# The last slots of each layer nested in one another, so that the first unused one ends the layer

## The chip, the cores and the metric

The kernel runs on one core of one Trainium2 chip. The metric is device time in microseconds; the figure of a kernel is the median of its runs. Engines are named PE (TensorE), PEld (its weight loads), DVE, ACT, POOL (GpSimd) and SP; a name with a q behind it (PEldq, POOLq) is that engine's instruction queue, where branches, register operations and semaphore operations run.

## The reference, cut to what matters

A linear attention with complex decay over 4 x 8 heads of 768 steps gives 3072 tokens of 384 numbers. Two mixture-of-experts layers follow; this is the first, and the second differs by a bias on the logits that hangs on the token's modality:

```
logits = x @ w_gate                       # 3072 x 384 times 384 x 8
expert_idx = argmax(logits); gate_w = softmax(logits)[expert_idx]
for e in range(8):
    xe = x[expert_idx == e]
    h = maximum(xe @ w1[e], 0.0)          # 384 -> 1024
    out[expert_idx == e] = gate_w * (h @ w2[e])   # 1024 -> 384
```

All is float32. How many tokens an expert gets is known only when the kernel runs.

## The kernel before, in words

The attention and the first routing come first. Then `expert_layers` runs both layers in one block, each engine with its own program. The tokens of a layer are sorted by expert into slots of 128 rows. 3072 tokens fill 24 slots; since each expert's last slot may be partly empty there are up to 31 (`NSLOT`). `Route.order` writes a table `expert` with one word per slot, read from the end of the sorted list: the number of the slot's expert in the order of use, or 16 more where the slot is past the last one in use.

`slots` (L1314) makes the program of a layer L (0 or 1) for every engine. It writes the slots in three stretches: the first ones one by one, then a loop whose body holds four (`DEEP`), then the rest one by one; `STATIC[L]` has the bounds, (0, 20) and (8, 28). For every slot, `one` reads the slot's word into a register (L1319, `value_load`), and asks whether it is 16 or more (L1324, `If(e >> 4)`). If so the engine does `unused`, which only waits for the slot before and moves the semaphores on as a used slot would; if not, it does `slot`. Only the first 8 slots of layer 1 are not asked.

`slot` is, on PE: transpose the next slot's rows (L1582), then a second question on the weights' buffer (`If(e & 1)`, L1613) with the whole body, `products`, written twice, once per buffer: 24 products into `ps_h` (L1594) and 8 into `ps_y` (L1603). ACT copies the transposed rows and applies Relu. DVE scales by the gate (L1498), and in layer 0 also makes the next layer's logits (L1504). POOL gathers the rows of the slot after the next two (L1400) and scatters this slot's results (L1415) by indirect DMA. SP loads the next expert's weights when `slot_done` says that a buffer is free, and at the end waits for the last scatter. `hook` puts pieces of the next routing between slots.

Between the layers PE, ACT and DVE make up one more slot's counts (L1641 to L1645 on PE), so that layer 1 starts at count 32. The block ends with a DRAIN on each engine and a barrier (shown under L1345).

Of the kernel before, what the change touches and what calls it, by code (L numbers as in the profile page):

```python
# [13 lines left out]
P = 128  # L14
# [1230 lines left out]
WHOLE = 8  # L1245
# [3 lines left out]
def expert_layers(nc, x_dram, w1s, w2s, weights, tables, const, w_gate, bias):  # L1249
# [16 lines left out]
    w1_sb, w2_sb, w_loaded = weights["w1"], weights["w2"], weights["loaded"]  # L1266
    STATIC = ((0, 20), (WHOLE, 28))
    with ExitStack() as ctx:
# [44 lines left out]

        def slots(eng, L, slot, unused, hook):  # L1314

            first, last = STATIC[L]

            def one(n, i, j):
                e = eng.value_load(tab(L, n)["expert"][0:1, bass.ds(n, 1)], min_val=0, max_val=4 * E)  # L1319
                if isinstance(n, int) and n < (0, WHOLE)[L]:  # L1320
                    slot(L, n, i, j, e)
                else:
                    ahead = not isinstance(n, int) or n + 1 < NSLOT
                    with eng.If(e >> 4):  # L1324
                        if unused is not None:
                            unused(L, n, ahead)
                    with eng.Else():
                        slot(L, n, i, j, e)

            for n in range(first):  # L1330
                hook(L, n)
                one(n, n // DEEP, n % DEEP)
            if first == WHOLE:
                hook(L, first)
            with eng.Fori(first // DEEP, last // DEEP) as i:
                for j in range(DEEP):
                    one(i * DEEP + j, i, j)
            for n in range(last, NSLOT):
                hook(L, n)
                one(n, n // DEEP, n % DEEP)  # L1340

        def until(j, n):
            return 16 * len(range(j, n, DEEP))

        with nc.Block() as block:  # L1345
# [46 lines left out]
            def _(pool):  # L1392
# [46 lines left out]
                for L in range(2):  # L1439
                    slots(pool, L, slot, None, hook)  # L1440

            @block.scalar
            def _(act):
# [20 lines left out]
                def unused(L, n, ahead):  # L1464
# [5 lines left out]
                    act.sem_inc(h_act, NB)  # L1470

                def hook(L, n):
                    if (L, n) == (0, 24):
# [6 lines left out]
                for L in range(2):  # L1480
                    if L == 1:
                        act.wait_ge(t_copied, count(NSLOT - 1, credit=2))
                        act.sem_inc(t_copied, 1)
                        act.sem_inc(h_act, NB)
                        act.wait_ge(ready, 1)
                    copy_turned(L, 0, 0)
                    slots(act, L, slot, unused, hook)

            @block.vector
            def _(dve):  # L1490
# [22 lines left out]
                def unused(L, n, ahead):  # L1513
                    dve.wait_ge(y_ready, count(n - 1 + BASE[L], credit=2))
                    dve.sem_inc(y_ready, 1)
                    if L == 0:
                        dve.wait_ge(logit_made, count(n - 1, credit=2))
                        dve.sem_inc(logit_made, 1)

                def hook(L, n):  # L1520
# [45 lines left out]
                for L in range(2):  # L1566
                    if L == 1:
                        dve.wait_ge(y_ready, count(NSLOT - 1, credit=2))
                        dve.sem_inc(y_ready, 1)
                    slots(dve, L, slot, unused, hook)  # L1570

            @block.tensor
            def _(pe):
# [44 lines left out]
                def unused(L, n, ahead):  # L1618
# [6 lines left out]
                    pe.sem_inc(slot_done, 1)  # L1625

                def hook(L, n):
                    if (L, n) == (0, 24):
# [10 lines left out]
                for L in range(2):  # L1639
                    if L == 1:  # L1640
                        pe.wait_ge(turned, count(NSLOT - 1, credit=2))  # L1641
                        pe.wait_ge(slot_done, count(NSLOT - 1, credit=2))
                        pe.sem_inc(turned, 1)
                        pe.sem_inc(h_done, NB)  # L1644
                        pe.sem_inc(slot_done, 1)  # L1645
                        pe.wait_ge(ready, 1)
                    turn(L, 0, 0, 0)
                    slots(pe, L, slot, unused, hook)

# [59 lines left out]
```

## Time and profile before

| | us |
|---|---|
| runs before (3): median, lowest, highest | 982.54, 979.85, 983.95 |
| the profiled execution: its own time | 982.93 |
| its span, first to last instruction | 981.2 |
| PE busy in the span | 861.2 (88%) |
| layer 0, from PE's first products to its last | 351.9 to 672.7 |
| layer 1, from PE's first products to its last | 684.5 to 964.8 |

In this profile the scale of DVE runs 54 times (29 in layer 0 and 25 in layer 1, by the two scatters of POOL), so 2 slots of layer 0 and 6 of layer 1 are unused. The busy table does not count branches, register and semaphore operations. These are seen only in the view of one source line, under the queue names.

### The profile page before, as it was taken

The numbers are of one execution on the slowest core, as the hardware profiler recorded it, in microseconds if no ns is written. First come the engines' busy times: TensorE is split into PE (matmuls) and PEld (weight loads), VectorE is DVE, ScalarE is ACT, GpSimd is POOL, SyncE is SP. The second block draws the span as 40 slices with busy tenths as digits, with TensorE's granted clock in tenths as the row PEclk, the third lists the DMA queues.
The fourth block names the chain that finished last, engine by engine and source line by source line (L and its number), as shares of the span: only waits on it lengthen the run. The fifth ranks groups of instructions, "written<-read, shape, count | busy, mean of one in ns | idle before, by whom it ended". The sixth has DMA issues, their size and how long they took to land. (4 is left out here: it accounts for less than half of the span.)

```text
span 981.2 us, 18210 instructions
## 1 busy us (share of the span) xinstructions
PE 861.2 (88%) x6096; PEld 713.1 (73%) x6097; DVE 436.9 (45%) x1075; ACT 296.8 (30%) x472; POOL 302.5 (31%) x338
## 2 busy tenths in 40 slices
PE   1369999987996379999999999995999999999993
PEld 0248888887796368788778877884888877887782
DVE  7677587795743834344334434864181000000000
ACT  6956786876331011111111111111111111111110
POOL 6563746547100123223222322151112222222220
PEclk9998999999898679999999999997999999999997
DMA  9144454723031773241404414054001141014410
GB/s 283 38 129 105 113 122 114 192 53 72 21 86 34 264 276 120 97 154 40 161 32 153 167 41 157 18 182 166 22 17 47 42 171 33 32 40 168 156 34 21
DMA packets 124704, 102.41 MB, mean 104 GB/s; under 512 B 94892, under 2 KB 114388, under 8 KB 124496
## 3 DMA queue, kind: packets, MB, share of 16 engines
q1 hardware_dynamic: 117392, 80.27, 27.1%
q0 software_dynamic: 7232, 21.05, 6.5%
q8 instruction: 53, 0.87, 0.4%
q14 instruction: 27, 0.22, 0.1%
HBM read 82.42 MB, written 20.05 MB: 104 GB/s over the span
## 5 line engine op out<-in xcount | busy, mean ns | idle before, releaser
L1594 PE MATMUL e_ps_h<-e_x_t,all_w 128*128 128x128 f32 x2592 | 301.4, 277 | 3.8 <-issue 3.8
L1594 PEld LDWEIGHTS e_ps_h<-e_x_t,all_w 128*128 128x128 f32 x2592 | 296.7, 194 | 4.5 <-issue 4.5
L1603 PE MATMUL e_ps_y<-all_w,e_h 128*128 128x384 f32 x864 | 287.6, 486 | 0.0
L1603 PEld LDWEIGHTS e_ps_y<-all_w,e_h 128*128 128x128 f32 x864 | 160.0, 190 | 100.1
L1498 DVE TENSOR_SCALAR e_y<-e_ps_y,all_t_gate 128x384 f32<-128x384 f32 x54 | 33.4, 618 | 394.3 <-PE e_ps_y L1603 391.6
L1461 ACT ACTIVATE e_h<-e_ps_h 128x512 f32<-128x512 f32 x108 | 64.6, 598 | 238.5 <-PE e_ps_h L1594 238.5
L1450 ACT COPY e_x_t<-e_ps_x 128x384 f32<-128x384 f32 x56 | 26.8, 479 | 312.0 <-PE e_ps_x L1582 312.0
L1504 DVE SCALAR_TENSOR_TENSOR e_terms<-e_y,e_wg 128x384 f32<-128x384 f32 x232 | 113.6, 555 | 2.8
L1415 POOL DMA_INDIRECT x_dram<-e_y,e_to x29 | 35.2, 1213 | 193.8 <-DVE e_y L1498 192.9
L1415 POOL DMA_INDIRECT out_dram<-e_y,e_to x25 | 25.5, 1018 | 196.3 <-DVE e_y L1498 187.2
L1400 POOL DMA_INDIRECT e_x<-x_dram,e_of x59 | 63.1, 1070 | 48.4 <-POOL e_of L1396 48.4
L731 PE MATMUL at_ps_s<-at_q_t,at_k_t 96*128 96x128 f32 x384 | 52.4, 281 | 6.0 <-DVE at_scores L606 3.8
L731 PEld LDWEIGHTS at_ps_s<-at_q_t,at_k_t 96*128 96x128 f32 x384 | 47.7, 196 | 7.8 <-issue 6.6
L1582 PEld LDWEIGHTS e_ps_x<-all_ident,e_x 128*128 128x128 f32 x168 | 22.2, 146 | 34.1 <-issue 16.0
L753 PE MATMUL at_ps_s<-at_tot_l,at_suffix 128*128 128x384 f32 x24 | 13.1, 636 | 36.7 <-POOL at_tot_l L301 36.6
L1582 PE MATMUL e_ps_x<-all_ident,e_x 128*128 128x128 f32 x168 | 29.1, 284 | 17.5 <-DMA e_x<-x_dram,e_of 10.2
L459 ACT COPY at_k_t<-at_ps_t 96x512 f32<-96x512 f32 x48 | 27.9, 581 | 45.6 <-PE at_ps_t L744 45.6
L790 PE MATMUL at_ps_y<-at_scores,at_vs 128*64 128x128 f32 x384 | 36.7, 278 | 3.7 <-issue 3.7
L719 PE MATMUL at_ps_u<-at_vb,at_k_hat 128*96 128x96 f32 x384 | 38.8, 265 | 0.0
L287 POOL TENSOR_TENSOR at_wb<-at_wb,at_re 128x768 f32<-128x768 f32 x12 | 24.0, 2016 | 45.0 <-ACT at_wb L403 45.0
L719 PEld LDWEIGHTS at_ps_u<-at_vb,at_k_hat 128*96 128x96 f32 x384 | 37.6, 181 | 0.0
L301 POOL TENSOR_TENSOR at_tot_l<-at_ls 128x768 f32<-128x768 f32 x12 | 31.5, 2639 | 17.7 <-DVE at_ls L538 17.7
(231 smaller groups left out, 993.3 us busy)
## 6 DMA issues: line engine op xcount, KB each, us to landing
all_w<-in_moe_w_dram SPq DMA_DIRECT2D x26, 1536.0 KB, 10.0
at_re<-in_a_re_dram SPq DMA_DIRECT2D x12, 384.0 KB, 3.7
at_im<-in_a_im_dram SPq DMA_DIRECT2D x12, 384.0 KB, 4.3
at_q<-in_q_dram SPq DMA_DIRECT2D x12, 384.0 KB, 4.8
at_k<-in_k_dram SPq DMA_DIRECT2D x12, 384.0 KB, 5.1
at_vb<-in_v_dram SPq DMA_DIRECT2D x24, 192.0 KB, 3.4
at_vs<-in_v_dram SPq DMA_DIRECT2D x48, 96.0 KB, 3.1
x_dram<-at_x SPq DMA_DIRECT2D x48, 96.0 KB, 2.2
```

The lines of the kernel that those rows point to most:

```text
L301: nc.gpsimd.tensor_tensor(tot_l[:, n % 2], both[0], both[1], ALU.add).then_inc(tot_made, 1)
L719: last = nc.tensor.matmul(ps_u[0:R, at:at + R], k_hat[:, r, h, j].rearrange("p z d -> p (z d)"), vb[:, n % 2, :, h, j * D:(j + 1) * D], st ...
L731: last = nc.tensor.matmul(ps_s[i % 2][:, h * P:(h + 1) * P], k_t[:, n % 2, half * HP + h, at], q_t[:, n % 2, half * HP + h, at], start=Tru ...
L790: last = nc.tensor.matmul(ps_y[h % 2 * HALF:(h % 2 + 1) * HALF, pair * P:(pair + 1) * P], vs[:, n % 2, c, h], scores[:, c, h], start=True, ...
L1400: pool.indirect_dma_start(x[L][:, j], None, x_dram[L], bass.IndirectOffsetOnAxis(ap=of[L][:, j:j + 1], axis=0), bounds_check=bound).then_i ...
L1415: pool.indirect_dma_start(x_dram[L + 1], bass.IndirectOffsetOnAxis(ap=to[L][:, j:j + 1], axis=0), y[L][:, j], None, bounds_check=bound, oo ...
L1461: nc.scalar.activation(h[:, b * FB:(b + 1) * FB].rearrange("p c t -> p (c t)"), ps_h[b][:], ACT.Relu).then_inc(h_act, 1)
L1498: nc.vector.tensor_scalar(y[L][:, j], ps_y[j % 2][:, 0:DO], tab(L, n)["gate"][:, bass.ds(n, 1)], None, ALU.mult).then_inc(y_ready, 1)
L1504: last = nc.vector.scalar_tensor_tensor(out=terms[:, k], in0=y[L][:, j], scalar=1.0, in1=wg[:, k], op0=ALU.mult, op1=ALU.mult, accum_out=e ...
L1582: last = nc.tensor.transpose(ps_x[j % 2][:, c * P:(c + 1) * P], x[L][:, j, c * P:(c + 1) * P], const["ident"][:])
L1594: last = nc.tensor.matmul(ps_h[f // FB][:, f % FB * P:(f % FB + 1) * P], w1_sb[:, b, c, f * P:(f + 1) * P], x_t[:, j % 2, c], start=(c == ...
L1603: last = nc.tensor.matmul(ps_y[j % 2][:, 0:DO], h[:, f], w2_sb[:, b, f], start=(f == 0), stop=(f == FC - 1))
```

## The change

The first 24 slots of a layer are no longer asked on any engine. The loop of layer 1 ends at slot 24 instead of 28. From slot `NEST[L]` on (28 in layer 0, 24 in layer 1) the slots are written by `rest`: the question on slot n stands inside the used branch of slot n - 1, and the word of slot n + 1 is read at the head of slot n instead of behind it. The unused branch holds, in layer 0, a new function `over(n)` on PE, ACT and DVE, which waits once for the last used slot and moves each semaphore on by what all slots from n to 31 would have added; the extra slot between the layers is part of it. In layer 1, and on POOL in both, it holds nothing.

```
-    STATIC = ((0, 20), (WHOLE, 28))
+    STATIC = ((0, 20), (WHOLE, 24))
+    NEST = (28, 24)
...
-                if isinstance(n, int) and n < (0, WHOLE)[L]:
+                if not isinstance(n, int) or n < N // P:
                     slot(L, n, i, j, e)
...
-            for n in range(last, NSLOT):
+            for n in range(last, NEST[L]):
                 hook(L, n)
                 one(n, n // DEEP, n % DEEP)
+
+            def rest(n, e):
+                with eng.If(e >> 4):
+                    if over is not None and L == 0:
+                        over(n)
+                with eng.Else():
+                    if n + 1 < NSLOT:
+                        following = eng.value_load(tab(L, n + 1)["expert"][0:1, bass.ds(n + 1, 1)],
+                                                   min_val=0, max_val=4 * E)
+                    slot(L, n, n // DEEP, n % DEEP, e)
+                    if n + 1 < NSLOT:
+                        rest(n + 1, following)
+                    elif over is not None and L == 0:
+                        over(NSLOT)
+
+            rest(NEST[L], eng.value_load(tab(L, NEST[L])["expert"][0:1, bass.ds(NEST[L], 1)],
+                                         min_val=0, max_val=4 * E))
...
+                def over(n):
+                    pe.wait_ge(turned, count(min(n, NSLOT - 1), credit=2))
+                    pe.wait_ge(slot_done, count(n - 1, credit=2))
+                    pe.sem_inc(turned, max(NSLOT - n, 1))
+                    pe.sem_inc(h_done, NB * (BASE[1] - n))
+                    pe.sem_inc(slot_done, BASE[1] - n)
...
                 for L in range(2):
                     if L == 1:
-                        pe.wait_ge(turned, count(NSLOT - 1, credit=2))
-                        pe.wait_ge(slot_done, count(NSLOT - 1, credit=2))
-                        pe.sem_inc(turned, 1)
-                        pe.sem_inc(h_done, NB)
-                        pe.sem_inc(slot_done, 1)
                         pe.wait_ge(ready, 1)
```

How the instructions stand, first on PE, in layer 1, from the end of the loop. Before, this is the loop's end and slot 28 (then 29 and 30 follow in the same form). ISA and REGISTER_ALU belong to the reading of the word and to the question.

```order
L1335 COMPARE_AND_BRANCH
L1319 TENSOR_LOAD all_t2_expert
L1319 ISA x2
L1324 REGISTER_ALU
L1324 COMPARE_AND_BRANCH
L1324 UNCONDITIONAL_BRANCH
L1582 MATMUL e_ps_x1<-all_ident,e_x1 128x128 x3
L1613 REGISTER_ALU
L1613 COMPARE_AND_BRANCH
```

Of the change, the same place on PE, where slot 24 begins:

```order
L1336 COMPARE_AND_BRANCH
L1357 TENSOR_LOAD all_t2_expert
L1357 ISA x2
L1344 REGISTER_ALU
L1344 COMPARE_AND_BRANCH
L1344 UNCONDITIONAL_BRANCH
L1349 TENSOR_LOAD all_t2_expert
L1349 ISA x2
L1607 MATMUL e_ps_x1<-all_ident,e_x1 128x128 x3
L1638 REGISTER_ALU
L1638 COMPARE_AND_BRANCH
```

The read of slot 25 has moved ahead of slot 24's work; and where L1324's branch led past one slot, L1344's leads past all slots up to 30.

Second, PE at the layers' boundary, the end of the last slot of layer 0 and the first of layer 1. Before (the semaphore operations of L1643 to L1645 are not listed):

```order
L1603 MATMUL e_ps_y0<-all_w2,e_h 128x384 x8
L1615 UNCONDITIONAL_BRANCH
L1582 MATMUL e_ps_x0<-all_ident,e_x1 128x128 x3
L1319 TENSOR_LOAD all_t1_expert
L1319 ISA x2
```

Of the change:

```order
L1628 MATMUL e_ps_y0<-all_w2,e_h 128x384 x8
L1640 UNCONDITIONAL_BRANCH
L1347 UNCONDITIONAL_BRANCH
L1607 MATMUL e_ps_x0<-all_ident,e_x1 128x128 x3
L1320 TENSOR_LOAD all_t1_expert
L1320 ISA x2
```

Layer 1 still stands right behind the code of slot 30; what has moved is from where it is reached: from slot 29's unused branch directly, over the code of slots 29 and 30.

Third, POOL at the end of its program, the last two slots of the change; before, each slot read its own word (L1319) at its head, behind the scatter of the one before.

```order
L1344 REGISTER_ALU
L1344 COMPARE_AND_BRANCH
L1344 UNCONDITIONAL_BRANCH
L1349 TENSOR_LOAD all_t2_expert
L1349 ISA x2
L1427 COPY e_to1<-all_t2_to 128x1
L1433 DMA out_0_dram<-e_y1,e_to1 3072x384
L1344 REGISTER_ALU
L1344 COMPARE_AND_BRANCH
L1344 UNCONDITIONAL_BRANCH
L1427 COPY e_to1<-all_t2_to 128x1
L1433 DMA out_0_dram<-e_y1,e_to1 3072x384
```

Behind the scatter stands now only the question, no read.

## Rows read from the trace of the kernel before

**Rows 1.** Windows: stretch, its us, busy us and count by engine, clock, DMA share, GB/s.

```profile
372.00:664.00 292.00, 292.00 (x1819) 234.49 (x1818) 144.91 (x537) 44.28 (x80) 84.91 (x113) 1.00 0.32 111
686.00:960.00 274.00, 274.00 (x1717) 221.77 (x1717) 37.52 (x93) 41.25 (x75) 59.72 (x96) 1.00 0.20 69
```

**Rows 2.** Line L1324 (the question), 600 to 665 us, counts and ns min/median/max.

```profile
L1324 POOLq COMPARE_BRANCH  x6: 45/45/45, 604.3 to 663.7; - x6
...
L1324 PEldq COMPARE_BRANCH  x5: 218/232/237, 609.6 to 658.4; - x5
```

**Rows 3.** Chain that ended last, 960 us to the end: start us, us, what.

```profile
959.91 4.85 PE e_ps_y L1603 x15
...
964.97 0.63 DVE e_y L1498
...
966.56 0.88 POOL out_dram L1415
```

**Rows 4.** Line L1345 (end of the block), from 960 us.

```profile
L1345 POOLq EVENT_SEMAPHORE  x2: 17/17/17, 981.0 to 981.1; - x2
L1345 ACTq DRAIN  x1: 14/14/14, 966.3 to 966.3; - x1
L1345 SPq DRAIN  x1: 7/7/7, 969.4 to 969.4; - x1
L1345 POOLq DRAIN  x1: 9310/9310/9310, 971.7 to 971.7; - x1
L1345 DVEq DRAIN  x1: 17/17/17, 972.2 to 972.2; - x1
L1345 PEldq DRAIN  x1: 15/15/15, 977.6 to 977.6; - x1
```

**Rows 5.** Line L1415 (the scatter), from 960 us, and its landing.

```profile
L1415 POOL DMA_INDIRECT out_dram<-e_y,e_to x1: 1018/1018/1018, 966.4 to 966.4; - x1
...
DMA to landing us min/median/max: 2.5/2.5/2.5
```

**Rows 6.** Line L1206, 326 to 345 us: POOL's DRAIN ahead of the expert layers.

```profile
L1206 POOLq DRAIN  x1: 2274/2274/2274, 326.9 to 326.9; - x1
```

**Rows 7.** Line L1324, 965 to 970 and 970 to 972 us, then around 972.6 and 975.6.

```profile
L1324 POOLq COMPARE_BRANCH  x8: 34/38/40, 966.9 to 969.9; - x8
L1324 PEldq COMPARE_BRANCH  x5: 76/169/177, 965.2 to 969.0; - x5
...
L1324 PEldq COMPARE_BRANCH  x3: 70/76/287, 970.2 to 972.0; - x3
...
L1324 PEldq COMPARE_BRANCH  x1: 1852/1852/1852, 972.6 to 972.6; - x1
...
L1324 PEldq COMPARE_BRANCH  x1: 1847/1847/1847, 975.6 to 975.6; - x1
```

**Rows 8.** DMA queue of instruction code, 971 to 979 us: packets, MB.

```profile
q8 instruction: 3, 0.05, 2.4%
```

**Rows 9.** PE at 672 to 680 us: line L1623 (wait for slot 28), then L1324.

```profile
L1623 PEldq EVENT_SEMAPHORE  x1: 3262/3262/3262, 669.4 to 669.4; - x1
...
L1324 PEldq COMPARE_BRANCH  x1: 295/295/295, 673.2 to 673.2; - x1
...
L1324 PEldq COMPARE_BRANCH  x1: 3687/3687/3687, 674.7 to 674.7; - x1
```

**Rows 10.** Line L1613 (question on the buffer), 680 to 685 us.

```profile
L1613 PEldq COMPARE_BRANCH  x1: 3605/3605/3605, 680.6 to 680.6; - x1
```

**Rows 11.** Chain that ended last, 676 to 686 us.

```profile
678.78 0.06 PEldq L1645
...
679.03 1.75 PE e_ps_x L1582 x6
...
684.52 1.62 PE e_ps_h L1594 x6
```

**Rows 12.** Windows across the layers' boundary, columns as in rows 1.

```profile
674.00:676.00 2.00, 0.00 (x0) 0.00 (x0) 2.00 (x9) 0.00 (x0) 1.15 (x1) 0.75 0.95 254
...
680.00:682.00 2.00, 0.76 (x3) 0.36 (x3) 1.73 (x10) 0.95 (x2) 0.88 (x2) 0.50 1.08 407
682.00:684.00 2.00, 0.00 (x0) 0.00 (x0) 0.36 (x1) 0.00 (x0) 0.00 (x0) 0.50 0.62 225
```

**Rows 13.** Line L1613, 585 to 595 us.

```profile
L1613 PEldq COMPARE_BRANCH  x2: 288/1220/2152, 587.1 to 588.8; - x2
```

**Rows 14.** Line L1509 (layer 0's last logits), 676 to 679 us.

```profile
L1509 DVE TENSOR_TENSOR e_logit<-e_eight,e_bias_of x1: 167/167/167, 677.3 to 677.3; 128x8 f32<-128x8 f32 x1
```

**Rows 15.** Line L1319 (reading the word) on PE, 959 to 963 us.

```profile
L1319 PEldq TENSOR_LOAD <-all_t_expert x1: 300/300/300, 960.5 to 960.5; - x1
```

More of the change, by code:

```diff
@@ L1312, in tab, with slots @@
             return tables[L][0 if isinstance(n, int) and n < (0, WHOLE)[L] else 1]
-        def slots(eng, L, slot, unused, hook):
+        def slots(eng, L, slot, unused, over, hook):
             first, last = STATIC[L]
@@ L1439, in _ @@
                 for L in range(2):
-                    slots(pool, L, slot, None, hook)
+                    slots(pool, L, slot, None, None, hook)
             @block.scalar
@@ L1470, in unused @@
                     act.sem_inc(h_act, NB)
+                def over(n):
+                    act.wait_ge(t_copied, count(min(n, NSLOT - 1), credit=2))
+                    act.wait_ge(h_act, count(n - 1, per=NB, credit=NB))
+                    act.sem_inc(t_copied, max(NSLOT - n, 1))
+                    act.sem_inc(h_act, NB * (BASE[1] - n))
                 def hook(L, n):
@@ L1481, in _ @@
                     if L == 1:
-                        act.wait_ge(t_copied, count(NSLOT - 1, credit=2))
-                        act.sem_inc(t_copied, 1)
-                        act.sem_inc(h_act, NB)
                         act.wait_ge(ready, 1)
                     copy_turned(L, 0, 0)
-                    slots(act, L, slot, unused, hook)
+                    slots(act, L, slot, unused, over, hook)
             @block.vector
@@ L1518, in unused, with over @@
                         dve.sem_inc(logit_made, 1)
+                def over(n):
+                    dve.wait_ge(y_ready, count(n - 1, credit=2))
+                    dve.sem_inc(y_ready, BASE[1] - n)
+                    if n < NSLOT:
+                        dve.wait_ge(logit_made, count(n - 1, credit=2))
+                        dve.sem_inc(logit_made, NSLOT - n)
                 def hook(L, n):
@@ L1566, in _ @@
                 for L in range(2):
[L1567 to L1570, printed above, removed]
+                    slots(dve, L, slot, unused, over, hook)
             @block.tensor
@@ L1625, in unused, with over @@
                     pe.sem_inc(slot_done, 1)
+                def over(n):
+                    pe.wait_ge(turned, count(min(n, NSLOT - 1), credit=2))
[3 more added lines that the diff above has]
+                    pe.sem_inc(slot_done, BASE[1] - n)
                 def hook(L, n):
@@ L1640, in _ @@
                     if L == 1:
-                        pe.wait_ge(turned, count(NSLOT - 1, credit=2))
-                        pe.wait_ge(slot_done, count(NSLOT - 1, credit=2))
-                        pe.sem_inc(turned, 1)
-                        pe.sem_inc(h_done, NB)
-                        pe.sem_inc(slot_done, 1)
                         pe.wait_ge(ready, 1)
                     turn(L, 0, 0, 0)
-                    slots(pe, L, slot, unused, hook)
+                    slots(pe, L, slot, unused, over, hook)
 def program(nc, q, k, v, a_re, a_im, w_gate_1, w1_1, w2_1, modality, w_gate_2, bias, w1_2, w2_2, out):
```

## The prediction

> **What bounds the kernel now.** I read the windows over the two layers first. From 372 to 664 us and from 686 to 960 us PE is busy in every microsecond, at full clock [rows 1]. What an engine's queue does between two slots there (reading the word, the question) is hidden behind the products already handed to PE. The reader is to see 292.00 of 292.00 and 274.00 of 274.00: no edit of the steady slots can be worth anything unless it takes a product away. So I looked at the two places where PE stands still: between the layers, and behind the last product.
>
> **The end.** The chain of work ends with PE's last product at 964.8, DVE's scale from 964.97, and POOL's scatter, whose engine part ends at 966.56 + 0.88 = 967.44 [rows 3]. The span ends at 981.2, so 13.8 us follow in which nothing counted as busy runs. The line of the block's end says who is late [rows 4]: ACT is through at 966.3, SP at 969.4 (it has waited for the scatter, issued at 966.4 and landed 2.5 us later [rows 5]), DVE at 972.2, PE at 977.6. POOL comes to its DRAIN at 971.7, and that takes 9.31 us, to 981.0; the barrier takes 0.2 more. So POOL is last and PE 3.4 us behind it.
>
> What keeps them there are the six unused slots of layer 1. POOL steps over them from 966.9 to 971.7 [rows 7], some 0.9 us each. PE waits for slot 24's products until 964.8 and is through at 977.6: most steps take a fraction of a microsecond, but the last two branches take about 1.85 us each [rows 7], and in these microseconds the queue that carries instruction code moves 3 packets of together 0.05 MB, some 16 KB each [rows 8]. PE waits for its own program. A branch over one slot's code leads onto the next piece, which isn't there yet.
>
> **The boundary.** PE ends layer 0 at 672.7, when the queue's wait for slot 28 ends (669.4 + 3.26). Slot 29's branch is at 673.2 and takes 0.295 us; slot 30's is at 674.7 and takes 3.69 us [rows 9]. Then come the extra slot's semaphores (678.8), six transposes from 679.03, and the question on the buffer at 680.6, which takes 3.61 us [rows 10]; the products start at 684.52 [rows 11]. That is 11.8 us in which PE does 1.75 us of work. The two long branches are twice as long as those at the end. The windows tell why I hold them for the same thing: from 674 to 682 the DMA engines are full with the next expert's weights (share 0.95 to 1.08), and empty out in 682 to 684 [rows 12].
>
> The Trainium skill, in "Runtime: NRT & Kernel Launch", section "Instruction fetch mechanics", says that code is held in blocks of 16 KiB with sequential prefetch, and that a taken branch whose target is outside the current window must fetch before it can go on. The packets of the last microseconds agree with it in size, and the 1.85 and 3.69 us are what it costs here. By "Control Flow Timing" in "Advanced Engine Details and Errata" a compare-and-branch would be some 0.11 us; by that figure the two long branches of the end would be 0.2 us and not 3.7, and the measurement decides.
>
> **The change, part by part.**
>
> *No question for the first 24.* On PE 0.23 us of branch and on POOL 0.045 us, in each of some 40 slots [rows 2]. All of it lies beside products [rows 1]: zero. If the cover were gone it would be 40 x 0.23 = 9 us, but PE has no idle microsecond there to give back.
>
> *The word read ahead.* One read of 0.30 us is moved from behind a slot's work to its head on every engine [rows 15]. The same number of reads is made, still beside PE's products. The last is saved on POOL, where it stood between the scatter and the end; it is part of the next term.
>
> *Six unused slots of layer 1 become one branch.* POOL: behind the scatter only the question is left, so POOL's DRAIN can begin when the scatter's engine part ends, at 967.44. What the DRAIN then costs no row shows, since there is one such DRAIN in the trace. The nearest are: 9.31 us with indirect DMAs behind it [rows 4], and 2.27 us in the first routing [rows 6], which is the end of the engine's running operation and without any such DMA. In rows 4 the DRAIN began 2.4 us after the last scatter had landed (969.4 by SP), so nothing that one can see was still in flight; I take the 9.31 us for a cost of the DRAIN itself that starts with it. 967.44 + 9.31 + 0.2 = 976.95 against 981.2: **4.25 us saved**. Bounds: nothing at all, if its end hangs on the last DMA's issue and not on its own start; and 9.31 - 2.27 = 7.0 us more, if the length came from something in the six steps, but then SP (969.4) and PE would be last and hold the end above 969.7.
>
> PE: the wait for slot 24's products is gone too, since the unused branch of layer 1 holds nothing. PE's queue is through with slot 24's products at about 960.4, when it reads the next word [rows 15]. Then one long branch over six slots of code. At 1.85 us, or 3.69, it is over by 965, under PE's last products. If it had to bring in all code on the way: the two last long branches begin, and end, some 3.0 us apart (972.6 and 975.6, 1.85 us each), each one block [rows 7, 8]; six slots are some six blocks, 18 us, to 979. I take the single price, and keep this as a rival.
>
> DVE and ACT: DVE would be through near 966 instead of 972.2, ACT is early as it is. What is late next: POOL's DRAIN still.
>
> *Two unused slots of layer 0 and the extra one become `over(29)` and one branch.* PE still waits for slot 28 (672.7), does three semaphore operations as before, and branches at 673.2. What falls away lies between the start of slot 29's branch and the start of slot 30's: 674.7 - 673.2 = 1.5 us [rows 9] (the 0.295 us branch, a read of the word, the question, the counts). The long branch remains, since layer 1's code is still not there: 3.69 us if the weights press on it as before. The three semaphore operations between the layers go as well; they are `over`'s now, ahead of its branch instead of those of slot 29. Then transposes, and the second long branch, 3.61 us. With both prices unchanged all of layer 1 moves ahead by **1.5 us**. Bounds: above, both branches at the quiet 1.85 us would give 1.5 + 1.84 + 1.76 = 5.1 us; below, the branch now leads over two slots instead of one and could cost a second wait of 1.85 us: 1.5 - 1.85 = -0.3 us. The weights' load is tied to slot 28's end and stays where it is; rows 12 show full DMA engines over just this stretch, so I stay at the loaded price.
>
> Who else is waited for there: ACT's and DVE's `over` wait for the same last slot and do less than before. DVE makes logits until 677.5 [rows 14], but its routing steps are needed two slots later. POOL's gather is released by PE's count and moves with it.
>
> *Code that is written one by one.* Layer 1 runs slot 24 outside the loop now. Behind a loop the code may be missing: the branch in layer 0 at 588.8 took 2.15 us [rows 13], and PE stayed busy all the same [rows 1]. Zero, with 3.69 - 2.15 = 1.5 us as upper bound if a wait took the loaded price.
>
> **Sum.** 4.25 + 1.5 = 5.8 us. The profiled execution took 982.93 us: 977.2. It stands 0.39 above the median of the runs, so 976.8.
>
> **Rivals.**
>
> *A. Both terms as they stand*: 976.8. For it: the DRAIN began with nothing in flight.
>
> *B. The boundary gives nothing*, because the second long branch ends when the weights have landed and not 3.6 us after it began. For it: it ended at 684.2, just as the DMA engines emptied [rows 12]. Against: the first one ended at 678.4 in full traffic. 976.8 + 1.5 = 978.3.
>
> *C. The DRAIN's cost starts only when the scatter has landed.* 969.4 + 9.31 + 0.2 = 978.9 instead of 976.95, some 1.9 us later: 978.7 in all. Nothing in the trace speaks against it, since there both lie ahead of the DRAIN.
>
> *D. The DRAIN ends at a fixed distance from the last indirect DMA*: only the boundary is left, 982.54 - 1.5 = 981.0. Against it: POOL runs one indirect DMA behind the other without any such pause.
>
> *E. PE brings in all blocks of the long branch*, and is through near 979.0 where POOL is at 976.8: with the barrier 979.2, so the end gives 2.0, and with the boundary 3.5: 979.0.
>
> *F. Slower: the new places of the code make branches wait where PE feels it.* All static code moves to other places relative to the blocks, in layer 0's slots 20 to 28 and layer 1's 0 to 7 and 24, 18 slots. A wait of 2.15 us did not show on PE [rows 1, 13], so a loaded one of 3.69 us shows as 1.5 us at most. Four such slots eat the gain of 5.8; with six, 9.2 us, the time is 982.54 + 3.4 = 985.9. Against it: the only wait of this kind in the steady slots of the trace is that of 588.8 us, and it showed nothing. A rule of this mechanism also stands in the skill's "Instruction fetch mechanics" ("kernels prefer full unrolling where possible"): it speaks for longer static code and against this rival, and for neither term of the sum.
>
> That the change doesn't do what it says would be that the slots past the first unused one are still stepped through. The order of the instructions excludes it: the branch leads past them.
>
> **How the numbers follow.** A 0.45, B 0.15, C 0.17, D 0.12, E 0.04, F 0.05, and 0.02 for more than the sum (both long branches short, 973). The forecast is A's, 976.8. The runs before spread over 4.1 us, so each case is good to some 1.5 us. The range has to take in B, C and D: 974.5 to 982.5, which leaves F out and the tail of the gains. 0.5% is 4.9 us, about what a measurement of this kernel can tell from no change, so the line is at 977.6: A is beyond it in about three of four cases, B and C in one of four. Faster 0.43, same 0.53, slower 0.04.
>
> **What would show it.** In the profile after: POOL's DRAIN starts below 968 and takes 9.3 us (A), or 11 to 12 us (C), or 13 to 14 (D). PE's DRAIN stands near 965 (one price) or near 979 (E). At the boundary PE has one long branch from about 0.5 us behind its last product, and a second one of about 3.6 us at L1638; PE's pause is 10.3 us instead of 11.8. PE is busy without a gap in the steady slots. The prediction is wrong if PE's windows show idle time there, or if the DRAIN's end stays 14.6 us behind the scatter's issue.

## The result, and the profile after

| | us |
|---|---|
| before, median of 18 runs (lowest, highest) | 982.36 (978.93, 987.16) |
| after, median of 18 runs (lowest, highest) | 977.67 (970.30, 980.21) |
| ratio after to before, 95% interval | 0.9941 [0.9920, 0.9961] |
| the profiled execution of after: its own time, its span | 971.24, 969.6 |

The change makes the kernel faster by 0.59%, which is 5.8 us, with an interval from 3.8 to 7.9 (982.36 times 0.0039 and 0.0080). The 5.8 us are the difference of the means; the medians in the table differ by 4.7 us. The prediction said 976.8, 5.8 us saved; the median is 0.9 above the 976.8 and inside the range.

The two profiled executions differ by 11.7 us, twice what the runs say. The row for the end of the attention stage tells why. Nothing of the change has run by then. First the profile of after, the line of that stage's last DRAINs:

```profile
L202 DVEq DRAIN  x1: 17/17/17, 307.4 to 307.4; - x1
```

The same row in a second profile of the same kernel (after_again, below):

```profile
L202 DVEq DRAIN  x1: 17/17/17, 314.2 to 314.2; - x1
```

and in the profile of before:

```profile
L202 DVEq DRAIN  x1: 17/17/17, 313.6 to 313.6; - x1
```

So the first profile of after was 6.2 us ahead in code that both kernels share, and its twin 0.6 us behind. Most of that arises at one place, two additions on DVE in the attention (L562, from 235 to 250 us), first in after, then in after_again:

```profile
L562 DVE TENSOR_TENSOR at_tot_t<-at_im x2: 2052/2103/2154, 240.3 to 242.3; 128x384 f32<-128x384 f32 x2
...
L562 DVE TENSOR_TENSOR at_tot_t<-at_im x2: 545/3101/5657, 242.2 to 247.8; 128x384 f32<-128x384 f32 x2
```

The products that wait for them start at 242.4 in after and at 248.0 in after_again. The long addition of 5.7 us ends, in after_again at 247.9, just behind the last of four multiplications that POOL makes one after the other, from 240.4 to 247.5. It is there in before and in ten more of the fourteen profiles of this case; after, end_only and drain_late lack it, and are the three in which the attention ended before 310 us. Why the addition is held in some executions and not in others no run isolates.

All stages are therefore counted from the attention's end. In the table "rest" is the span less the attention's end; a layer is PE's first to last product; the end is what follows PE's last product of all. All in us.

| kernel | attention's end | layer 0 | pause | layer 1 | end | rest |
|---|---|---|---|---|---|---|
| before | 313.6 | 320.7 | 11.87 | 280.2 | 16.49 | 667.6 |
| after | 307.4 | 321.9 | 10.46 | 279.9 | 12.05 | 662.2 |
| after_again | 314.2 | 320.8 | 10.41 | 281.0 | 12.04 | 662.2 |

The rest is 5.4 us shorter, in both profiles of after. The end gave 4.4 and the pause 1.4; against them stand differences of up to 1.2 us in the layers, which also show between the two profiles of the same kernel. They lie in the first slot of each layer, while the granted clock is still at its lower level (0.50). In layer 1 the clock comes back 3.5 us behind the first product in after and 5.7 us behind it in after_again (rows of both where it does, columns as in [rows 1]):

```profile
680.00:682.00 2.00, 2.00 (x16) 2.00 (x14) 0.00 (x0) 0.00 (x0) 0.00 (x0) 0.74 0.00 0
...
688.00:690.00 2.00, 2.00 (x15) 2.00 (x15) 0.00 (x0) 0.60 (x1) 0.00 (x0) 0.73 0.00 0
```

From PE's last product of layer 0 to its last of layer 1's first slot it is 24.6 us in before, 22.9 in after and 23.9 in after_again: the boundary's gain is 1.7 or 0.7 us there, beside the 1.4 of the pause.

The steady slots, windows over after's two layers (columns as in [rows 1], whose rows these answer to; the second stretch stops at 950 us since this kernel ends earlier):

```profile
372.00:664.00 292.00, 292.00 (x1820) 234.78 (x1820) 144.65 (x538) 44.97 (x81) 82.32 (x111) 1.00 0.32 111
686.00:950.00 264.00, 264.00 (x1650) 212.47 (x1649) 37.50 (x93) 39.28 (x71) 58.64 (x94) 1.00 0.21 71
```

PE is busy in all of 292.00 and 264.00 us, as before: neither the question that went nor the reads that moved show anywhere.

The end of the block in after, the line of its last instructions (answers to [rows 4]):

```profile
L1363 POOLq EVENT_SEMAPHORE  x2: 17/17/17, 969.4 to 969.5; - x2
L1363 ACTq DRAIN  x1: 87/87/87, 953.0 to 953.0; - x1
L1363 PEldq DRAIN  x1: 452/452/452, 957.1 to 957.1; - x1
L1363 DVEq DRAIN  x1: 65/65/65, 958.3 to 958.3; - x1
L1363 POOLq DRAIN  x1: 10262/10262/10262, 959.1 to 959.1; - x1
L1363 SPq DRAIN  x1: 7/7/7, 962.0 to 962.0; - x1
```

The scatter ahead of it (answers to [rows 5]), line L1433 of after:

```profile
L1433 POOL DMA_INDIRECT out_dram<-e_y,e_to x1: 1022/1022/1022, 959.0 to 959.0; - x1
...
DMA to landing us min/median/max: 2.5/2.5/2.5
```

POOL's DRAIN now begins just behind the scatter's issue, at 959.1. It takes 10.262 us, but the first 0.95 of these are the scatter's own engine part, which ends at 958.99 + 1.02 = 960.01. From there to the DRAIN's end at 969.32 are 9.31 us, what [rows 4] had. PE's DRAIN stands at 957.1, half a microsecond ahead of the end of PE's last product (957.5), so PE's queue no longer counts at all.

PE's branches. The boundary, lines L1344 (question on a slot) and L1638 (question on the buffer) in after, and then L1344 at the end:

```profile
L1344 PEldq COMPARE_BRANCH  x2: 85/2098/4110, 663.2 to 667.6; - x2
...
L1638 PEldq COMPARE_BRANCH  x1: 3869/3869/3869, 673.4 to 673.4; - x1
...
L1344 PEldq COMPARE_BRANCH  x2: 75/1918/3761, 953.2 to 953.3; - x2
```

At the boundary the same two long branches stand as in [rows 9, 10], each a little longer (4.11 for 3.69, 3.87 for 3.61). The branch over six slots at the end took 3.76 us, in which PE worked off products that it had been handed, so it cost nothing. In each of the three long branches one packet of code moves, of some 16 KB, also where the branch leads over six slots (the queue's row in the windows 667.6:671.6, 673.4:677.3 and 953.2:957):

```profile
q8 instruction: 1, 0.02, 2.4%
...
q8 instruction: 1, 0.02, 1.5%
...
q8 instruction: 1, 0.02, 2.2%
```

In before the packets of the two branches of 1.85 us in [rows 7] had begun ahead of them (before, windows 971:972.5 and 975:975.6):

```profile
q8 instruction: 1, 0.02, 4.9%
...
q8 instruction: 1, 0.02, 9.6%
```

The chain of waits of after across the boundary (start us, us, what) shows the two branches as the pause:

```profile
664.88 2.26 PE e_ps_y L1628 x7
667.14 4.72 issue
671.86 1.68 PE e_ps_x L1607 x6
...
674.04 3.55 issue
677.60 2.48 PE e_ps_h L1619 x10
```

Of 10.46 us, 4.72 and 3.55 are issue, and nearly all of that are the two branches of 4.11 and 3.87. The weights are in flight all the while, windows of after (columns as in [rows 1], answers to [rows 12]):

```profile
668.00:670.00 2.00, 0.00 (x0) 0.00 (x0) 2.00 (x9) 0.00 (x0) 1.05 (x1) 1.00 0.69 143
670.00:672.00 2.00, 0.14 (x1) 0.17 (x2) 1.91 (x9) 0.00 (x0) 1.16 (x3) 0.70 1.02 406
...
674.00:676.00 2.00, 0.00 (x0) 0.00 (x0) 0.81 (x4) 0.03 (x1) 0.00 (x0) 0.50 1.06 396
```

### The profile page after: what moved, and what is told of

It reads as the page before. It is cut to its first block, busy times and chain, and to the rows that moved or that the text cites. A ratio compares the mean times of both kernels' runs of the same rounds, so it can differ in the third digit from the quotient of the medians.

```text
span 969.6 us, 17506 instructions
## 1 busy us (share of the span) xinstructions
PE 860.1 (89%) x6096; PEld 711.5 (73%) x6097; DVE 434.9 (45%) x1075; ACT 296.6 (31%) x472; POOL 303.6 (31%) x338
## 4 chain that ended last, share of the span: by engine, by line
PE 62%; issue 1%; DMA 1%; POOL 0%; DVE 0%; ACT 0%; POOLq 0%
PE e_ps_h L1619 30%; PE e_ps_y L1628 29%; PE e_ps_x L1607 2%; PE e_ps_t L945 1%; DMA e_x<-x_dram,e_of 1%; POOL out_dram L1433 0%; DVE e_y L1519 0%; ACT e_x_t L1468 0%; PE e_ps_r L935 0%; PE e_ps_r L936 0%; POOL e_of L1414 0%; POOLq L1344 0%; POOLq L1431 0%; POOLq L1411 0%; POOLq L1417 0%
## 5 line engine op out<-in xcount | busy, mean ns | idle before, releaser
L1433 POOL DMA_INDIRECT x_dram<-e_y,e_to x29 | 34.1, 1175 | 196.0 <-DVE e_y L1519 185.7
L1433 POOL DMA_INDIRECT out_dram<-e_y,e_to x25 | 25.5, 1021 | 196.5 <-DVE e_y L1519 194.8
```

Source lines behind the costliest of these rows:

```text
L1433: pool.indirect_dma_start(x_dram[L + 1], bass.IndirectOffsetOnAxis(ap=to[L][:, j:j + 1], axis=0), y[L][:, j], None, bounds_check=bound, oo ...
```

## The experiments

Stage lengths are counted as in the table above; the times are medians of 4 to 10 runs, with the ratio to the kernel before on the same chip. The end and the pause repeated to within 0.05 us between the two profiles of after, while its two medians differ by 2.2 us, so single microseconds are read from the stages.

**The parts by themselves.** First the change again, unaltered.

> The changed kernel, once more, for a second profile of it. The two parts of the layers' time as in the first one: pause 10.5 us, end 12.05 us behind PE's last product. The first profile ran 6.3 us ahead of the kernel before already when the attention's code ended (307.4 against 313.6 us), where nothing is changed. If that is the execution's own scatter, the attention's end should stand elsewhere now (up to 314) and the time go with it; if it belongs to the change, it should stand near 307 in every profile of it. Ratio 0.994.

975.47 us, ratio 0.9927 [0.9891, 0.9964]; its stages are in the table. The 6.8 us by which the two profiles differ are those of the attention's end.

Only the question taken away in the first 24 slots, everything else as before:

```
-    STATIC = ((0, 20), (WHOLE, 28))
+    STATIC = ((0, 20), (WHOLE, 24))
...
-                if isinstance(n, int) and n < (0, WHOLE)[L]:
+                if not isinstance(n, int) or n < N // P:
```

> From the kernel before: the first 24 slots are not asked, and layer 1's loop ends at 24 so that its last seven slots are written one by one; no nesting, so all unused slots are stepped through. My theory (what stands between used slots is hidden behind products): PE busy without a gap in the steady slots, 10.85 us a slot as before; pause between the layers 11.9 us as before, POOL's steps at the end as before. The end itself may get longer, since PE now steps over six static slots with one missing block of code each instead of two (some 3 us each): PE's DRAIN would then be some 15 to 19 us behind its last product instead of 12.9, later than POOL's end at 16.4. Time 982 to 986, ratio 1.000 to 1.003. Rival (the question itself costs PE): ratio below 0.998 and slots shorter than 10.85 us.

983.11 us, ratio 0.9989 [0.9963, 1.0016]; pause 11.79, end 17.60, rest 668.6 against 667.6. The steady slots are as long as before, to within 0.05 us each. But the end became 1.1 us longer. PE's branches there, line L1324 of no_question:

```profile
L1324 PEldq COMPARE_BRANCH  x11: 76/402/2332, 966.9 to 981.4; - x11
```

Five of the eleven take between 1.65 and 2.33 us, at the end of layer 1 one for nearly every slot that is stepped over. Five packets of code move from 967 to 983.8 us, one for each. PE is through at 983.8, POOL at 982.3: PE has become the last. With slots 24 to 27 out of the loop, more of the code was still missing than the two pieces of [rows 7]. So this edit is free only because the nested branch takes those steps away.

Only the boundary (layer 0 nested, layer 1 as before):

```
-    STATIC = ((0, 20), (WHOLE, 24))
-    NEST = (28, 24)
+    STATIC = ((0, 20), (WHOLE, 28))
+    NEST = (28, NSLOT)
...
-                if not isinstance(n, int) or n < N // P:
+                if isinstance(n, int) and n < (0, WHOLE)[L]:
...
-            rest(NEST[L], eng.value_load(...))
+            if NEST[L] < NSLOT:
+                rest(NEST[L], eng.value_load(...))
```

> Only layer 0's last slots are nested, with over(n) in place of the unused slots and of the extra slot between the layers; layer 1 and the question on the first 24 as before. My theory: PE's pause from its last product of layer 0 to the first of layer 1 is 10.4 us instead of 11.9; behind PE's last product 16.5 us as before. Time 981.0, ratio 0.9985. Rival (nothing is won, the second branch ends with the weights): pause 11.9 us.

981.47 us, ratio 0.9985 [0.9952, 1.0018], which by itself is no result either way. In the profile the pause is 10.38 instead of 11.87 and the end 16.48, as before: 1.5 us from the boundary. The rest is 667.7, no shorter than before's, since layer 0's first slot, part of it at the lower clock as above, took 13.4 us here and 11.8 in before.

Only the end (layer 1 nested, layer 0 and the extra slot between the layers as before):

```
-    NEST = (28, 24)
+    NEST = (NSLOT, 24)
...
                     if L == 1:
+                        pe.wait_ge(turned, count(NSLOT - 1, credit=2))
+                        pe.wait_ge(slot_done, count(NSLOT - 1, credit=2))
+                        pe.sem_inc(turned, 1)
+                        pe.sem_inc(h_done, NB)
+                        pe.sem_inc(slot_done, 1)
```

(and the same on ACT and DVE, with the question and the guard as in the experiment before).

> Only layer 1's last slots are nested (from 24 on); layer 0, the extra slot between the layers and the question on the first 24 as before. My theory: from PE's last product to the end of the span 12.1 us instead of 16.5, POOL's DRAIN ending 9.3 us behind the end of the scatter's engine part; pause between the layers 11.9 us. Time 978.1, ratio 0.9955. Rival (DRAIN tied to the DMA's issue): 16.5 us.

976.88 us, ratio 0.9934 [0.9907, 0.9960]; end 12.05, pause 11.43. So 4.4 us come from the end. The two parts make up the whole; the pause is 0.4 shorter than before's, since the first of PE's branches is shorter here (3.15 for 3.69 us; the second took 3.64) with the code at another place.

**What is POOL's DRAIN waiting for?** The prediction let it start its 9.31 us with itself (A), with the scatter's landing (C), or with the last issue (D). Here POOL waits until SP has seen every scatter land:

```
+        landed = t_.sem("landed")
...
                         sp.sem_inc(granted, 1)
+                sp.sem_inc(landed, 1)
...
                     slots(pool, L, slot, None, None, hook)
+                pool.wait_ge(landed, 1)
```

> The changed kernel, with POOL waiting at its end until SP has seen the last scatter land, so that the DRAIN begins some 2 us later than the scatter's engine part ends, with no indirect DMA in flight. My theory (the DRAIN costs 9.3 us from its start or from the end of the engine's work, landed or not): the DRAIN takes 9.3 us, and the end moves out by 1.9 to 2.1 us against the changed kernel, to 14.0 us behind PE's last product. Rival (its cost starts with the landing): the end stays at 12.05 us and the DRAIN takes 7.3 us. Rival (a fixed distance from the last issue): the same 12.05.

979.50 us, ratio 0.9965 [0.9947, 0.9982]; end 14.18 instead of 12.05, rest 664.0. The end of the block in drain_late:

```profile
L1364 SPq DRAIN  x1: 7/7/7, 962.1 to 962.1; - x1
L1364 POOLq DRAIN  x1: 9306/9306/9306, 962.2 to 962.2; - x1
```

Begun 2.1 us behind the end of the scatter's engine part (960.1), it takes 9.306 us, and the end comes 2.1 us later. By C and D the DRAIN's end would not have moved with its start: both fall. The 9.3 us start with the DRAIN, once the engine is free.

But is it a fixed price? Here one more DRAIN stands on POOL ahead of slot 3 of layer 1, where 69 of the kernel's 113 indirect DMAs have been issued (59 gathers and 54 scatters in all):

```
+                    if (L, n) == (1, 3):
+                        nc.gpsimd.drain()
```

> The changed kernel, with one more DRAIN on POOL in layer 1, ahead of slot 3, where some 80 of the 113 indirect DMAs are behind it. If the 9.3 us are a fixed price of a DRAIN behind any indirect DMA: both take 9.3 us and the end is unchanged at 12.05 us behind PE's last product. If they grow with the number of indirect DMAs since the last DRAIN: the first takes some 7 us, the last some 3 us, and the end comes 6 us earlier. PE shows no gap in either case, as gathers run three slots ahead.

972.79 us, ratio 0.9891 [0.9859, 0.9922]; end 6.40. The added DRAIN and the last one, drain_twice:

```profile
L1445 POOLq DRAIN  x1: 6964/6964/6964, 732.8 to 732.8; - x1
...
L1363 POOLq DRAIN  x1: 4625/4625/4625, 965.2 to 965.2; - x1
```

The last DRAIN has 44 indirect DMAs behind it and takes 4.6 us, of which nearly 1.0 are the scatter's own engine part: 3.7 us. The one behind 69 takes 7.0, with a running scatter in it, whose engine part ends at 733.0 + 1.0 = 734.0; from there it is 5.7 us. All 113 took 9.31: 0.082 us for each indirect DMA since the last DRAIN fits all three (44 x 0.082 = 3.6; 69 x 0.082 = 5.7). It is an arrears that a DRAIN pays off. The 7 us at slot 3 fell on a POOL that had time for them: layer 1 took 281.1 us, as in after_again.

The extreme is a DRAIN ahead of every scatter:

```
                     pool.sem_inc(waited, 1)
+                    nc.gpsimd.drain()
```

> The changed kernel, with a DRAIN on POOL ahead of every scatter. In drain_twice the DRAIN behind 69 indirect DMAs took 7.0 us (running DMA included) and the last, behind the 44 that were left, 3.7 us from the end of the scatter's engine part; behind all 113 it takes 9.3: 0.082 us for each. If that is the law: each DRAIN here takes 0.2 us beyond the running work, and the last one ends 0.2 us behind the scatter's engine part, so that SP's wait for the landing sets the end, 4.75 us behind PE's last product. If a DRAIN also waits for what is still in flight, each takes up to 2.5 us; POOL has room for that in layer 1. Time 970, ratio 0.987.

969.67 us, ratio 0.9863 [0.9817, 0.9908]; end 5.25. Fifteen of these DRAINs, from 801 us on, and the one at the end, drain_each:

```profile
L1432 POOLq DRAIN  x15: 205/205/210, 801.3 to 953.2; - x15
...
L1363 POOLq DRAIN  x1: 2457/2457/2457, 965.3 to 965.3; - x1
```

0.205 us for two indirect DMAs each. It is their number that counts and not the time: the DRAIN at 637.9, 24.5 us behind the one before it and not 10.6 as these, took 0.213. The last takes 2.457 us though it has one behind it, and ends at 967.8; the scatter was issued at 964.9 and landed 2.8 us later, at 967.7. First the row of the DRAIN at 637.9, then that of two DRAINs with a gather ahead of them, issued at 735.0 and 741.1, which landed 3.1 to 3.2 us later:

```profile
L1432 POOLq DRAIN  x1: 213/213/213, 637.9 to 637.9; - x1
...
L1432 POOLq DRAIN  x2: 1818/1842/1867, 736.4 to 742.6; - x2
```

They end at 738.3 and 744.4, 0.1 us behind these landings. So a DRAIN also waits for what is in flight; at 9.3 us of arrears that was hidden.

Ordinary operations leave no arrears. POOL's DRAIN in the attention, behind 98 of them and no indirect DMA, in after:

```profile
L202 POOLq DRAIN  x1: 46/46/46, 247.3 to 247.3; - x1
```

Each indirect DMA of this kernel comes with one copy of its list and moves up to 128 rows. Whether the arrears go by the DMA, by its copy or by its rows no run separates.

And no DRAIN on POOL at all, since SP waits for every scatter anyway:

```
-        with nc.Block() as block:
+        with nc.Block(no_gpsimd_drain=True) as block:
```

> The changed kernel, with the expert block built so that POOL has no DRAIN at its end; every gather and scatter is still waited for by SP. My theory: the DRAIN is the last thing, and without it the end is set by SP's wait for the scatter (4.5 us behind PE's last product) and the barrier: 4.8 us instead of 12.05, so 970.4 us, ratio 0.987. Rival (the 9.3 us are work that something else must wait for, and come back elsewhere): the end stays near 12 us.

969.77 us, ratio 0.9871 [0.9844, 0.9898]; end 4.75. The end of the block in no_drain:

```profile
L1363 SPq EVENT_SEMAPHORE  x2: 17/17/17, 966.4 to 966.6; - x2
L1363 POOLq EVENT_SEMAPHORE  x2: 17/17/17, 966.4 to 966.5; - x2
...
L1363 SPq DRAIN  x1: 7/7/7, 966.3 to 966.3; - x1
```

SP, 4.5 us behind PE's last product, is last: scale, scatter, landing. The end is now made of nothing but work that must be done.

**What makes PE's two branches long?** The prediction put their length down to the weights in flight. Here the load of the next expert's weights (all but the first) is held until PE has made the first half of h of layer 1's first slot:

```
                 for k in range(E):
+                    if k == 1:
+                        sp.wait_ge(h_done, NB * BASE[1] + 1)
```

> The changed kernel, with the load of layer 1's second expert held back until PE has made the first half of slot 0's products, so that no weights are on the way while PE fetches code between the layers. In the changed kernel's profile the two long branches there take 4.11 and 3.87 us. If the weights press on the fetches (what the prediction held): both come down, the first to 3.8 us (as the far branch at the end, 3.76 us) and the second to some 1.3 us, since its block's fetch then starts 0.7 us behind the first branch as it does in quiet times; pause 7.5 to 8 us instead of 10.5. If code fetches cost what they cost whatever else is on the queues: 10.5 us. The second expert is used from slot 9 on, so its load is in time.

975.92 us, ratio 0.9918 [0.9892, 0.9944]; pause 7.41 instead of 10.46. PE's two branches, late_weights:

```profile
L1344 PEldq COMPARE_BRANCH  x3: 85/238/3399, 660.4 to 675.0; - x3
...
L1640 PEldq COMPARE_BRANCH  x1: 1465/1465/1465, 680.1 to 680.1; - x1
```

The second branch falls from 3.87 to 1.47 us, the first only from 4.11 to 3.40. They are two different things. The first leads to code far away, and costs 3.4 us even with quiet DMA engines, like the 3.76 us at the end. The second is short when the DMA engines are free; the reading is that the piece of code behind the target is asked for when PE arrives there, and comes for the most part while PE transposes, unless the weights are in its way. The queue of code bears it out: in late_weights its packet begins at 679.1, 0.7 us behind the first branch's end and ahead of the question at 680.1, in after only at 674.9, 3.2 us behind the branch's end and behind the question at 673.4. The row for late_weights from 678.4 to 680.1 us:

```profile
q8 instruction: 1, 0.02, 3.9%
```

If so, the second should vanish when layer 1's start is moved so that no piece of code ends between the transposes and the question. 105 transposes are written into slot 30 of layer 0 (counted from 0), whose branch these tokens never take:

```
+                    if isinstance(n, int) and (L, n) == (0, NSLOT - 1):
+                        for _ in range(105):
+                            nc.tensor.transpose(ps_x[0][:, 0:P], x[L][:, 0, 0:P], const["ident"][:])
```

> The changed kernel, with 105 transposes written into the code of layer 0's slot 30 on PE, which isn't executed with these tokens: nothing more runs, but all of layer 1's code stands 210 instructions further on. By the blocks of code, whose bounds I place by the branches that took long, slot 0's question on the buffer and its target now lie in one block, where a bound lay between them. My theory (a branch waits only where it enters a block that isn't there): the first long branch between the layers stays at 4.0 us, the second falls from 3.9 to below 0.3 us, and the pause from 10.4 to 6.8 us; up to 2 us of it may come back as a gap inside slot 0's products, where the next bound now lies. Rival (the second branch is slow for its own sake, as the first question behind a long branch): 3.9 us and 10.4 us as before.

972.28 us, ratio 0.9901 [0.9865, 0.9937]; pause 6.85. PE's branches, code_moved:

```profile
L1344 PEldq COMPARE_BRANCH  x2: 85/2100/4114, 668.0 to 672.5; - x2
...
L1641 PEldq COMPARE_BRANCH  x2: 235/246/257, 678.3 to 687.4; - x2
```

The first branch is 4.11 us as in after, the second 0.26, with the weights in flight as in after. No packet of code moves from 676.6 to 679 us, between the two. Instructions that are never run are worth 3.6 us of pause, because of where they put the others. The rest is 4.6 us shorter than after's; the 1.0 beyond the pause lies in the layers' first slots.

**Together.** no_drain with late_weights, and both with code_moved:

> Both of the edits that won, in one kernel: no DRAIN on POOL at the end, and layer 1's second expert loaded after the first half of slot 0's products. If they are independent: pause 7.4 us, end 4.75 us behind PE's last product, together 10.3 us less than the changed kernel. Ratio 0.984. Rival: with the weights later, something in layer 1 waits for them (PE idle ahead of slot 9).

967.24 us, ratio 0.9852 [0.9813, 0.9891]; pause 7.92 (the first branch took 3.81 us this time), end 4.76.

> As no_drain_late_weights, and with layer 1's code moved on by 210 instructions as in code_moved. With no weights on the way the second long branch took 1.5 us, so moving the code can win 1.3 us more: pause 6.2 us, end 4.75 us. Ratio 0.983, the fastest of all.

962.52 us, ratio 0.9810 [0.9775, 0.9846]; pause 6.22, end 4.75, rest 649.7. PE's branches, all_three:

```profile
L1344 PEldq COMPARE_BRANCH  x3: 85/238/3485, 657.0 to 671.6; - x3
...
L1643 PEldq COMPARE_BRANCH  x3: 233/248/288, 666.7 to 686.0; - x3
```

The stages of all versions, in us:

| kernel | pause | first branch | second branch | end | rest |
|---|---|---|---|---|---|
| before | 11.87 | 3.69 | 3.61 | 16.49 | 667.6 |
| after | 10.46 | 4.11 | 3.87 | 12.05 | 662.2 |
| drain_twice | 10.49 | | | 6.40 | 657.1 |
| drain_each | 10.52 | | | 5.25 | 655.6 |
| no_drain | 10.44 | | | 4.75 | 655.1 |
| late_weights | 7.41 | 3.40 | 1.47 | 12.05 | 659.4 |
| code_moved | 6.85 | 4.11 | 0.26 | 12.05 | 657.6 |
| no_drain_late_weights | 7.92 | 3.81 | 1.63 | 4.76 | 652.5 |
| all_three | 6.22 | 3.49 | 0.25 | 4.75 | 649.7 |

all_three is the fastest version, 18.7 us below the kernel before on its chip and more than three times what the change itself brought. What is left of the pause is one far branch (3.49 us), the six transposes and the step to the first product.

## Why the prediction was right, and where its steps were not

- *The steady slots are worth zero.* Right: PE was busy without a gap, and no_question kept their length. The prediction did not say what this edit costs where the slots stay unnested: 1.1 us at the end.
- *The end, 4.25 us.* Measured 4.4 in the profile and in end_only. The step that carried it, that the 9.31 us start with the DRAIN and not with the landing or the issue, was right by drain_late, and C and D fell with it.
- *"A cost of the DRAIN itself."* The size held, the nature did not. It is no fixed price but 0.082 us for each indirect DMA since the last DRAIN. The prediction had 9.31 us behind indirect DMAs and 2.27 without any [rows 4, 6] side by side and read it as yes or no, not as a count. The term came out right only because the change leaves the count at 113, and that is luck.
- *That nothing was still in flight.* Right of that DRAIN: the scatter landed at 966.4 + 2.5 = 968.9 [rows 5] (the 969.4 of the prediction, also in C, is when SP was through), 2.8 us ahead of it. That one would also wait for a DMA in flight shows only in drain_each.
- *PE at the end: one long branch, 1.85 or 3.69 us.* It was 3.76, once, with one packet of code in it, and E falls, as PE's DRAIN stands at 957.1. But the low end was wrong: 1.85 us was the rest of a fetch already begun when PE arrived, and no far branch took less than 3.15. This cost nothing, since products covered either.
- *The boundary, 1.5 us.* Measured 1.4, and 1.5 in boundary_only. B falls: the second branch did not hold its end but moved ahead with the first. The two branches together were 0.7 us longer than taken over from [rows 9, 10]; the term came out all the same because the step from the first branch's end to the transposes fell from 0.62 to 0.17 us with the extra slot's semaphores, which the prediction had not counted, and because the long branch starts 1.6 us earlier behind the last product and not 1.5. That these cancel is luck. Over the whole boundary with layer 1's first slot, whose lower clock the prediction left out, the gain was 1.7 us in one profile and 0.7 in the other.
- *That the boundary's two branches are twice as long as those at the end because of the weights.* This is the step that failed. It holds for the second, which fell from 3.87 to 1.47 us with quiet DMA engines. The first fell only to 3.40, and took 3.81 in no_drain_late_weights, also without weights: its length is that of a far branch. The upper bound of 5.1 us for the boundary rested on this, as if both could be had at 1.85; late_weights gave 3.0 us more, 4.5 against before, and 2.4 of the 3.0 came from the second branch.
- *F, slower by the code's new places.* Nothing of it showed: PE has no gap in the steady slots. But its mechanism is real, as code_moved shows in the other direction: 3.6 us by place alone.
- *The chances.* The weight was split between faster and same by the line at 977.6, and the median fell 0.1 us from it. The ratio, 0.9941, is just beyond 0.5%, the medians by themselves just short of it, and the interval reaches down to 0.4%, so this split was as even as the measurement. That the median lies within 0.9 us of the forecast is partly luck, as two medians of the same kernel differ by 2.2.

In its nature the first branch agrees with the Trainium skill, "Runtime: NRT & Kernel Launch", section "Instruction fetch mechanics", by which a taken branch to code outside the window must fetch before it can go on. The rows on it are the 3.40 us of late_weights and the 3.76 us of after, with one packet of code in each. The same section's sequential prefetch would account for the second branch too, which shortens when the DMA engines are free; the packet that begins ahead of the question in late_weights, at 679.1 us, agrees with it.

## What to carry to other kernels

Look at what comes after the last product of the last engine as at a stage of its own: here it was 16.5 us, and 4.8 were left without POOL's DRAIN and the steps over unused slots. The largest piece was that DRAIN, which grows with the number of indirect DMAs since the last one. So leave it out where another engine waits for the last of them, or pay it earlier where POOL has time. A branch over unused code is not free where an engine has nothing queued: one far branch cost 3.1 to 4.1 us on PE whether it led over one slot or six, and a bound between pieces of code behind it up to 3.9 more with other DMAs in the way. So one branch should lead past all of it, and the traffic around it should wait. Before two profiles are compared, compare a stage that no edit touched.

## What was not expected of the hardware

- POOL's DRAIN took 9.31 us behind 113 indirect DMAs, 3.7 behind 44, 0.205 behind 2, 0.08 to 0.10 us for each, though in drain_late all had landed before it began. Why landed DMAs leave such arrears no run shows.
- 105 transposes that are never run, at the right place, shorten the kernel's pause from 10.46 to 6.85 us.
- PE's far branch costs 3.29 to 3.82 us without weights in flight (both at the end of layer 1, in end_only and drain_late) and 3.15 to 4.11 us with them (the 3.15 in end_only): it depends on traffic far less than the wait for the next piece of code (1.47 and 1.63 to 3.61 and 3.87).
- The same attention stage ended between 307.4 and 315.5 us over fourteen profiles, and the spread of the runs (9.9 us of after) is about that. About 5 us of it are DVE's one addition, which took 2.1 us in three of these profiles and 5.7 in eleven. What makes the eleven differ by up to 4 us among themselves stays open; it was not tried.
